# Gates loaded first, q and k in one transfer, the carried angle added on VectorE and the cap applied as a rectification on ScalarE, with new instruction orders

### What is the reference?

```python
def _attn_ref(q, k, v, a_re, a_im):            # B=4, H=8, S=768, D=48
    mag = np.sqrt(a_re * a_re + a_im * a_im)
    scale = np.minimum(mag, 0.999) / (mag + 1e-06)
    a_re_n, a_im_n = (a_re * scale, a_im * scale)
    for t in range(S):
        ar, ai = (a_re_n[:, :, t, :, None], a_im_n[:, :, t, :, None])
        new_re = ar * S_re - ai * S_im
        new_im = ar * S_im + ai * S_re
        kv = np.einsum('bhd,bhe->bhde', k[:, :, t], v[:, :, t])
        S_re, S_im = (new_re + kv, new_im)
        y[:, :, t] = np.einsum('bhd,bhde->bhe', q[:, :, t], S_re)
    return y
...
def reference(**kwargs):
    x = attn_out.transpose(0, 2, 1, 3).reshape(B * S, H * D)   # 3072 x 384
    x = _moe_ref(x=x, **moe_kwargs)     # 8 experts, the best one for each row, 384 -> 1024 -> 384
    return _moe2_ref(x=x, **moe2_kwargs)  # rows with x @ w_skip > 0 go through a second such layer
```

### What was edited?

- The transfers of gates, v, q and k are issued in a new order, the gates of (0, 0) first and batch by batch; q and k lie together in memory and come in one transfer for each (c, b).
- The cap is applied on ScalarE: relu(CAP - log), with the epsilon term added, is what is summed (the triangular matrix still holds the halves), with the exponentials' signs turned and biases that put the cap's share back. GpSimd's cap instruction is gone, and its last step of the logarithm becomes an addition.
- The carried angle is scaled and added in one VectorE instruction on one partition; GpSimd's scaling of the carry and its addition are gone.
- The reciprocal and the product after it are separate calls, the 12 small products of the biases are 2, and turn_k has one more wait.
- The lists of calls of all five engines are in another order. ScalarE's has three more table loads.

```diff
-            sp.dma_start(q_in[:, b], q[c][:, b]).then_inc(qk_loaded[b], 16)
-            sp.dma_start(k_in[:, b], k[c][:, b]).then_inc(qk_loaded[b], 16)
+            sp.dma_start(qk_in[:, b], qk[c][:, b]).then_inc(qk_loaded[b], 16)
...
+        load_gates(0, 0)
         load_v(0, 0)
+        load_qk(0, 0)
+        load_gates(0, 1)
         load_v(0, 1)
+        load_qk(0, 1)
+        load_gates(0, 2)
         load_v(0, 2)
+        load_qk(0, 2)
         load_v(0, 3)
         load_small()
-        load_gates(0)
-        load_qk(0, 0)
-        load_qk(0, 1)
-        load_qk(0, 2)
+        load_gates(0, 3)
         load_qk(0, 3)
...
-        def capped(c, b):
-
-            pool.wait_ge(logged, upto(c, b))
+        def log_magnitude(c, b):
+
+            pool.wait_ge(capped_ready, upto(c, b))
+            pool.wait_ge(eps_ready, upto(c, b))
             if c:
                 pool.wait_ge(log_cum, upto(c - 1, b))
                 pool.wait_ge(half_cum, c)
-            nc.gpsimd.tensor_scalar(loga[:, heads(b)], per_head(lns[:, b]), CAP, None, ALU.min).then_inc(capped_ready, 1)
-
-        def log_magnitude(c, b):
-            pool.wait_ge(eps_ready, upto(c, b))
-            pool.wait_ge(capped_ready, upto(c, b))
-            nc.gpsimd.tensor_tensor(loga[:, heads(b)], loga[:, heads(b)], per_head(sq[:, b, 1]),
-                                    ALU.subtract).then_inc(loga_ready, 1)
-
-        def in_radians(c):
-
-            pool.wait_ge(carry_loaded, 16 * c)
-            nc.gpsimd.tensor_scalar(carry[:], carry[:], 2.0 * math.pi, None, ALU.mult).then_inc(carry_ready, 1)
-
-        def carry_on(c, b):
-
-            pool.wait_ge(theta_ready, upto(c, b))
-            pool.wait_ge(carry_ready, c)
-            nc.gpsimd.tensor_tensor(theta[0:1, b], carry[:, b], theta[0:1, b], ALU.add).then_inc(carried, 1)
+            nc.gpsimd.tensor_tensor(loga[:, heads(b)], per_head(sq[:, b, 0]), per_head(sq[:, b, 1]),
+                                    ALU.add).then_inc(loga_ready, 1)
...
+        def capped(c, b):
+            act.wait_ge(logged, upto(c, b))
+            nc.scalar.activation(sq[:, b, 0], lns[:, b], ACT.Relu, scale=-1.0, bias=log_cap[:]).then_inc(capped_ready, 1)
+
...
-            nc.scalar.activation(grow[:, b], cum[b % 2][:, 0:GW], ACT.Exp).then_inc(grow_ready, 1)
+            nc.scalar.activation(grow[:, b], cum[b % 2][:, 0:GW], ACT.Exp, scale=-1.0, bias=cap_up[:]).then_inc(grow_ready, 1)
...
-            nc.scalar.activation(shrink[:, b], cum[b % 2][:, 0:GW], ACT.Exp, scale=-1.0).then_inc(shrink_ready, 1)
+            nc.scalar.activation(shrink[:, b], cum[b % 2][:, 0:GW], ACT.Exp, bias=cap_down[:]).then_inc(shrink_ready, 1)
...
-        def tangent(c, b):
+        def invert(c, b):
             dve.wait_ge(a_loaded[b], 16 * (c + 1))
             if c:
                 dve.wait_ge(cosine_ready, upto(c - 1, b))
             nc.vector.reciprocal(theta[:, b], a_in[:, b, 0]).then_inc(inverted, 1)
+
+        def tangent(c, b):
             dve.wait_ge(inverted, upto(c, b))
             nc.vector.tensor_tensor(theta[:, b], theta[:, b], a_in[:, b, 1], ALU.mult).then_inc(ratio_ready, 1)
+
+        def carry_on(c, b):
+
+            dve.wait_ge(theta_ready, upto(c, b))
+            dve.wait_ge(carry_loaded, 16 * c)
+            nc.vector.scalar_tensor_tensor(out=theta[0:1, b], in0=carry[:, b], scalar=2.0 * math.pi, in1=theta[0:1, b],
+                                           op0=ALU.mult, op1=ALU.add).then_inc(carried, 1)
...
-            nc.vector.tensor_tensor(qw[:].rearrange("p h d -> p (h d)"), q_in[:, b].rearrange("p h d -> p (h d)"),
+            nc.vector.tensor_tensor(qw[:].rearrange("p h d -> p (h d)"), qk_in[:, b, 0],
                                     grow[:, b], ALU.mult).then_inc(qw_ready, 1)
...
             if n > 3:
                 dve.wait_ge(u_full, n - 3)
+                dve.wait_ge(tp_full, 4 * (n - 3))
...
+        invert(0, 0)
         tangent(0, 0)
+        invert(0, 1)
+        turns(0, 0)
         tangent(0, 1)
+        invert(0, 2)
         tangent(0, 2)
+        invert(0, 3)
         tangent(0, 3)
-        turns(0, 0)
         turns(0, 1)
...
```

More of the change, by code:

```diff
@@ L277, with gated_attention @@
     cum: list
-def gated_attention(nc, ctx, prep, consts, banks, table, q, k, v, a, gate_w, modality_id, bias, rows_dram, rows2_dram):
-    NCH, CH, B, H, D = q.shape
+def gated_attention(nc, ctx, prep, consts, banks, table, qk, v, a, gate_w, modality_id, bias, rows_dram, rows2_dram):
+    NCH, CH, B, H, D = v.shape
     S = NCH * CH
@@ L403, in sp_program, with load_gates @@
     def sp_program(sp):
[L404 to L409, removed]
+        def load_gates(c, b):
+            if c:
+                sp.wait_ge(squared, upto(c - 1, b))
+                sp.wait_ge(ratio_ready, upto(c - 1, b))
+            sp.dma_start(a_in[:, b], a[c][:, b]).then_inc(a_loaded[b], 16)
         def load_qk(c, b):
@@ L454, in sp_program @@
+        load_gates(1, 1)
+        load_gates(1, 2)
         load_carry(1)
         load_fillers()
+        load_gates(1, 3)
         load_qk(1, 0)
+        load_gates(2, 0)
+        load_gates(2, 1)
         load_qk(1, 1)
         load_qk(1, 2)
+        load_v(1, 0)
+        load_gates(2, 2)
         load_qk(1, 3)
-        load_v(1, 0)
-        load_gates(2)
         load_v(1, 1)
+        load_gates(2, 3)
+        load_v(1, 2)
+        load_gates(3, 0)
+        load_gates(3, 1)
         load_carry(2)
-        load_v(1, 2)
+        load_gates(3, 2)
@@ L465, in sp_program @@
         load_qk(2, 0)
-        load_gates(3)
+        load_v(1, 3)
         load_qk(2, 1)
-        load_v(1, 3)
+        load_gates(3, 3)
+        load_v(2, 0)
         load_qk(2, 2)
-        load_v(2, 0)
+        load_carry(3)
         load_qk(2, 3)
-        load_carry(3)
+        load_gates(4, 0)
         load_v(2, 1)
-        load_gates(4)
+        load_gates(4, 1)
+        load_gates(4, 2)
+        load_gates(4, 3)
+        load_v(2, 2)
         load_qk(3, 0)
-        load_v(2, 2)
+        load_v(2, 3)
@@ L552, in biases @@
             for m in range(2):
[L553 to L556, removed]
+                nc.gpsimd.tensor_tensor(part[:, m].rearrange("p c b e -> p (c b) e"),
+                                        is_mod[:, m].rearrange("p c b -> p (c b)")[:, :, None].to_broadcast([P, NCH * B, E]),
+                                        bias_sb[:, m:m + 1, :].to_broadcast([P, NCH * B, E]), ALU.mult).then_inc(mod_ready, 1)
+            pool.wait_ge(mod_ready, 5)
             nc.gpsimd.tensor_tensor(added[:], part[:, 0], part[:, 1], ALU.add).then_inc(added_ready, 1)
@@ L844, in act_program @@
-        square(1, 0)
-        square(1, 1)
+        sine(0, 2)
         cosine(0, 2)
-        sine(0, 1)
+        sine(0, 3)
         nc.scalar.preload_act_table_set("natural_log_exp_and_others")
         growth(0, 0)
-        growth(0, 1)
         shrinkage(0, 0)
         shrinkage(0, 1)
-        square(1, 2)
-        growth(0, 2)
+        growth(0, 1)
+        shrinkage(0, 2)
+        growth(0, 2)
+        square(1, 1)
+        logarithms(0, 3)
+        logarithms(1, 0)
+        capped(0, 3)
@@ L855, in act_program @@
+        logarithms(1, 1)
+        capped(1, 0)
+        square(1, 2)
+        copy_out(0, 0, 0)
+        copy_out(0, 0, 1)
+        epsilon(0, 3)
+        epsilon(1, 0)
+        epsilon(1, 1)
+        copy_out(0, 0, 2)
+        copy_out(0, 0, 3)
         growth(0, 3)
-        shrinkage(0, 2)
         shrinkage(0, 3)
-        copy_out(0, 0, 0)
+        copy_out(0, 1, 0)
         square(1, 3)
-        logarithms(1, 0)
-        epsilon(1, 0)
-        nc.scalar.preload_act_table_set("trig_and_small")
@@ L881, in act_program @@
+        angle(1, 0)
+        keep_x(0, 0)
+        angle(1, 1)
+        capped(1, 1)
+        angle(1, 2)
+        capped(1, 2)
+        fold(0, 3)
+        copy_out(0, 1, 1)
+        square(2, 0)
+        copy_out(0, 1, 2)
+        square(2, 1)
+        copy_out(0, 1, 3)
+        square(2, 2)
+        cosine(0, 3)
+        nc.scalar.preload_act_table_set("natural_log_exp_and_others")
         logarithms(1, 3)
+        logarithms(2, 0)
         epsilon(1, 3)
-        keep_x(0, 0)
+        capped(1, 3)
@@ L884, in act_program @@
+        capped(2, 0)
+        logarithms(2, 1)
         copy_x(0, 0)
+        capped(2, 1)
+        logarithms(2, 2)
+        capped(2, 2)
+        copy_out(0, 2, 0)
+        copy_out(0, 2, 1)
+        epsilon(2, 0)
+        epsilon(2, 1)
+        copy_out(0, 2, 2)
+        epsilon(2, 2)
+        copy_out(0, 2, 3)
+        keep_x(0, 1)
         fold(1, 0)
-        copy_out(0, 2, 0)
         nc.scalar.preload_act_table_set("trig_and_small")
         cosine(1, 0)
-        sine(1, 0)
-        copy_out(0, 2, 1)
@@ L923, in act_program @@
         cosine(1, 3)
-        sine(1, 3)
-        nc.scalar.preload_act_table_set("natural_log_exp_and_others")
-        growth(1, 1)
-        copy_x(0, 2)
-        shrinkage(1, 1)
```

(417 more changed lines are left out.)

933 lines of the change are left out of this document (376 added, 557 removed).

### What did one profiled run look like?

How to read it: one execution, slowest core, us unless ns; L and a number is a source line. 1 busy time by engine, 2 the same in 40 slices (tenths; PEclk the granted TensorE clock), 3 DMA queues, 4 the chain that set the end, 5 groups by cost and what they waited for, 6 DMA issues and landing times. The chain is left out here.

```text
span 1062.0 us, 18333 instructions
## 1 busy us (share of the span) xinstructions
PE 993.4 (94%) x6758; PEld 838.5 (79%) x6758; DVE 518.1 (49%) x1577; ACT 341.8 (32%) x678; POOL 254.0 (24%) x270
## 2 busy tenths in 40 slices
PE   1688989898999799999999999999999999999995
PEld 0588879797999778788788788788787878888784
DVE  6999989888553376556556556554000000000000
ACT  5777868674643121211212212111111111111110
POOL 6767584737020111001001010011010101010010
PEclk9899889899999999999999999999999999999998
DMA  6223131312111694755567555765675556765550
GB/s 209 76 90 105 39 129 56 129 39 76 60 58 57 233 296 157 275 214 200 183 240 269 178 190 194 268 225 199 217 264 203 205 193 242 277 218 212 210 192 8
DMA packets 43736, 182.88 MB, mean 172 GB/s; under 512 B 7018, under 2 KB 26773, under 8 KB 33280
## 3 DMA queue, kind: packets, MB, share of 16 engines
q1 hardware_dynamic: 38144, 167.49, 45.6%
q0 software_dynamic: 5504, 14.22, 3.5%
HBM read 163.49 MB, written 20.92 MB: 174 GB/s over the span
## 5 line engine op out<-in xcount | busy, mean ns | idle before, releaser
L2509 PEld LDWEIGHTS cum<-e_xT,e_w_sb 128*128 128x128 f32 x2976 | 339.6, 192 | 8.8 <-issue 0.9
L2509 PE MATMUL cum<-e_xT,e_w_sb 128*128 128x128 f32 x2976 | 344.9, 276 | 0.7 <-ACT e_xT L2363 0.7
L2526 PE MATMUL sc<-e_w_sb,e_hT 128*128 128x384 f32 x992 | 330.2, 486 | 0.0
L2526 PEld LDWEIGHTS sc<-e_w_sb,e_hT 128*128 128x128 f32 x992 | 183.6, 190 | 115.0
L2367 ACT ACTIVATE e_hT<-cum 128x512 f32<-128x512 f32 x124 | 74.0, 597 | 427.3 <-PE cum L2509 427.3
L2462 DVE SCALAR_TENSOR_TENSOR e_xs_sb<-sc,e_xs_sb 128x384 f32<-128x384 f32 x31 | 19.2, 618 | 296.4 <-PE sc L2526 296.4
L2405 DVE CUSTOM_DVE_ANT_0 e_product<-e_xs_sb,e_gwb 128x384 f32<-128x384 f32 x279 | 135.8, 552 | 0.0
L2469 POOL DMA_INDIRECT rows_dram<-e_xs_sb,e_slot x31 | 33.3, 1076 | 318.1 <-DVE e_slot L2439 307.5
L2475 POOL DMA_INDIRECT out_x<-e_xs_sb,e_token x31 | 30.5, 982 | 295.0 <-DVE e_token L2460 285.2
L1771 PE MATMUL yp<-state_in,qkT 96*128 96x96 f32 x384 | 76.4, 282 | 4.8 <-DVE prob L1312 4.7
L1773 PE MATMUL yp<-v_in,prob 128*128 128x96 f32 x384 | 77.3, 284 | 0.0
(11 more groups left out here) (265 smaller groups left out, 1119.3 us busy)
## 6 DMA issues: line engine op xcount, KB each, us to landing
e_w_sb<-in_moe_w SPq DMA_DIRECT2D x80, 1536.0 KB, 6.9
e_xs_sb<-rows_dram SPq DMA_DIRECT2D x62, 193.0 KB, 5.7
a_in<-in_a SPq DMA_DIRECT2D x24, 384.0 KB, 4.6
v_in<-in_v SPq DMA_DIRECT2D x24, 192.0 KB, 2.5
q_in<-in_q SPq DMA_DIRECT2D x24, 192.0 KB, 2.4
k_in<-in_k SPq DMA_DIRECT2D x24, 192.0 KB, 2.6
rows_dram<-filler SPq DMA_DIRECT2D x20, 193.0 KB, 2.9
e_gwb<-in_moe_gates SPq DMA_DIRECT2D x1, 1728.0 KB, 9.4
```

What stands on the lines that cost most here:

```text
L2509: last = nc.tensor.matmul(hp[f // HB][:, (f % HB) * P:(f % HB + 1) * P], w1_sb[:, k % 2, c, f * P:(f + 1) * P], xT[:, g % 2, c, :], start= ...
L2526: last = nc.tensor.matmul(yp[g % 2], hT[:, f, :], w2_sb[:, k % 2, f, :], start=(f == 0), stop=(f == KF - 1))
```

### How fast was the old version?

| | before |
|---|---|
| median of 3 runs | 1064.2 us (1064.11 to 1064.77) |
| the profiled execution | 1063.69 us, span 1062.0 us |
| PE busy | 993.4 us (94%) |
| DVE busy | 518.1 us (49%) |
| ACT busy | 341.8 us (32%) |
| POOL busy | 254.0 us (24%) |
| mean granted TensorE clock | 0.974 |
| last attention instruction on PE before the experts' first | 360.6 us |
| first matmul on PE | 22.04 us |

### Faster or slower?

Faster: a run takes 3.2% less time than it did.

| | before | after |
|---|---|---|
| median | 1064.15 us (4 runs) | 1030.08 us (1027.97 to 1032.02, 4 runs) |
| ratio, 95% interval | | 0.9683 [0.9659, 0.9708] |
| span of the profiled execution | 1062.0 us | 1026.1 us (its time 1027.97 us) |
| TensorE busy / not busy | 993.4 / 68.6 us | 980.6 / 45.5 us |
| mean granted TensorE clock | 0.974 | 0.991 |

The change is faster by 34 us. All of it was won in the attention: the experts begin 36.3 us earlier and take as long as before. TensorE runs the same 6758 matmuls in 12.8 us less busy time and 23.1 us less idle time.

A forecast was written before the change was run, and what follows sets the result against it. VectorE was taken to bound the attention's first 200 us, TensorE the time from 300 us on. The terms 5 + 20 - 12 - 2, about 11 us, plus 2 for the new orders gave 13 us, 1051 us; range 1039 to 1062 us.

The forecast's parts named there:

- The experts' time: Expert layers after the attention: they start earlier, but their roughly 690 us stay as they are.
- Start, 5 us: Kernel start: gates issued at 0.8 us instead of 4.15 us let VectorE's first reciprocal begin sooner, saving 5 us.
- Contention, minus 20 us: VectorE's SBUF multiplies in the attention: taking 80 us off GpSimd removes half of their 39 us excess, saving 20 us.
- the forecast's premise that VectorE's work sets the time of the first 200 us: Attention, first 200 us: VectorE, not TensorE, sets the time; VectorE busy 22.8 of 25 us between 75 and 100 us.
- Carried additions, 12 us: VectorE in the attention: it gains 20 additions, at most 0.62 us each, costing 12 us.
- ScalarE, 2 us: ScalarE: 24 rectifications and three table loads, 16 us, mostly in idle time in late chunks; only 2 us charged, for loads.
- the new orders should let TensorE begin before 22 us and recover 2 more: TensorE's start: the re-ordered calls let it begin before 22 us, saving 2 us more.
- The rival: Attention: multiplies owe little to removed work, VectorE's 12 us stand, ScalarE's 16 us bind, only start won: 1070 us; slower 0.10.

### Why the gain was more than twice the forecast

The forecast was 13 us, to 1051 us; 34 us were measured, to 1030 us, outside of the range of 1039 to 1062 us. The direction, and the terms for the start, the contention and the added work, were right for the edits that they name; the term for the new orders was far too small, and what it acts on, TensorE's waits past the start and the slower clock behind them, was missed. The experts' time stayed as it was, as forecast (699.7 and 700.0 us).

**The main cause** is that the moved arithmetic and the new orders together, and neither alone, take away most of TensorE's waits and of its time at the slow clock in the attention. Up to the experts' first transpose TensorE was idle 6.1 us less in the first 50 us and 17.4 us less after them, and busy 12.7 us less. In medians:

| | old orders and loads | new orders and loads |
|---|---|---|
| cap and carry on GpSimd | 1064.2 us | 1072.5 us |
| cap on ScalarE, carry on VectorE | 1055.3 us | 1030.1 us |

Moving the arithmetic alone gave 8.9 us, the new orders and loads alone lost 8.3 us, both gave 34 us (by the ratios to the kernel before, measured beside each, 10, 7 and 34 us). With all of the change but the four engines' orders the kernel took 1057.2 us, with a ratio to before of 0.9951 against 0.9683 for all of it: those orders are worth 0.0268 of 1064 us, about 28 us, where the rest of the change is in place. That kernel also has q and k in one transfer and 2 products of the biases instead of 12, and shows no gain from them. The old load order put back into the changed kernel gave 0.9819, so that the loads are worth about 14 us there.

**Start, 5 us: right in size.** Issuing the first gates at 0.8 us let VectorE begin at 4.03 us instead of 10.01 us, and that edit alone gave 5.3 us. It is not a free-standing term, though: with the moved arithmetic, the whole new load order and the old engine orders nothing was added (0.9951 against 0.9903 without the loads, intervals that overlap), as ScalarE's old list squared the last gates before it did the first angle.

**Contention, minus 20 us: right for the moved work.** With the arithmetic alone moved, VectorE's five kinds of multiply with both operands in SBUF fell from 124.1 to 106.3 us, by 17.8 us; with the whole change they fell to 94.9 us, by 29.2 us. One of them, the multiply of q by its weights (qw), with GpSimd's scaling of the carry beside it, had taken 3.57 us where 0.55 is its undisturbed time. The multiply that masks the scores, which reads one operand from PSUM, did not move (684 and 686 ns in the mean). The Trainium skill's GPSIMD Engine Reference, section 1, says that GpSimd shares its SBUF interfaces with VectorE, with contention for, among others, VectorE instructions that have two inputs in SBUF; by both kinds of row the trace agrees. Dummy instructions of the removed kinds, put on GpSimd in the changed kernel and awaited by nobody, cost 10.9 us (9.5 us by the ratios) and took the qw multiply from 0.607 to 0.773 us, so that GpSimd's activity alone carries a part of the effect. But VectorE's net saving over the whole change is 22.6 us, less than the 34 us won: the forecast's premise that VectorE's work sets the time of the first 200 us cannot account for the rest.

**Carried additions, 12 us, and ScalarE, 2 us: borne out in the main.** The 20 additions took 11.7 us. The rectifications took 14.5 us, and ScalarE did not become the limit: past 50 us TensorE's waits for it sum to 3.7 us, against 4.1 us before. The 2 us for the table loads were not measured apart. For the three terms of moved arithmetic 20 - 12 - 2 = 6 us were forecast, and that part alone gave 8.9 us.

**The failed step is "the new orders should let TensorE begin before 22 us and recover 2 more".** It treated the orders as a remainder of 2 us and looked for their worth at the start. TensorE did begin earlier, with a first pair of matmuls at 8.45 us and the next ones at 20.04 us, but most of the gain lies later. Before the change TensorE waited at the chunks' borders, and three such waits can be followed back to GpSimd, which was nearly full there: 2.65 us near 100 us for a carried addition behind the scaling of the carry; 2.41 us near 149 us for VectorE's mask, after a multiply of 0.96 us had taken 2.43 us beside GpSimd; and 3.49 us near 200 us for a copy of ScalarE, which had waited 3.84 us for GpSimd's logarithms. From 100 to 110 us TensorE got through 33 matmuls instead of some 89. All its waits from 50 us to the experts came to some 24 us before and 8 us after.

Then came the cost that the sum left out altogether. The granted clock fell to 0.50, which is 1.2 GHz instead of 2.4 GHz, at each of the three waits or right behind it, for about 10, 10 and 7 us; in stretches of 10 us the mean is 0.59, 0.51 and 0.71. After the change it is 1.00 from 50 to 1000 us. For the same 6758 matmuls TensorE was busy 12.8 us less and idle 23.1 us less; the second is the waits, and the first fits the slower clock given back. In the changed kernel with the old load order it is seen in the other direction: in a wait of 8.15 us for ScalarE the clock falls to 0.50, stays there for 13 us after the wait has ended, and the time is 13 us above that of the changed kernel. The Trainium skill's "TensorE: Matmul & The Clock Gate", Part 1, says that the gate sets one of two rates by how busy the engine has lately been. With 0.50 and 1.00 as the two levels, and each of these dips at or behind a wait, the traces agree. The rows of the first 20 us are not read so: after the change they say 1.00 where a first pair of 384-column matmuls took 1.62 us, as such a pair did at 0.50 (1.65 us) and not as at the full clock (0.81 us).

**The rival** of the prediction, that the stretched multiplies owe little to the removed work and ScalarE's 16 us bind, did not come about: moving the arithmetic made the old orders faster, not slower. Its terms, 1064 - 5 + 12, also make 1071 us with nothing added for those 16 us.

What stays open: which engine's order carries most. The lists of the four engines depend on one another, and no run here had one of them alone. Nor was the clock changed by itself; that its dips follow from the waits, and that they make up most of the 12.8 us, is read from their order in time and not shown by a run. In the changed kernel with the arithmetic put back, which took 1072.5 us, the carried additions stand where VectorE did them, and a better place on GpSimd was not tried.

### What carries over to other kernels?

Where a change moves work and also re-orders all engines, a sum of separate terms can miss most of the effect (here 8.9 us and a loss of 8.3 us alone, 34 us together): look for the stretches of 10 us in which the limiting engine thins out, name what fills the others there, and ask whether the moved work was it. Add to each such stretch what a slower clock costs behind it, taken from rows at either level. What a load order is worth depends on the engine orders beside it (here some 14 us beside the new ones and nothing beside the old), so neither is judged alone.

### What was not expected of the hardware?

A one-partition instruction on GpSimd takes as long as a full one: among the dummy instructions a scaling of 1x384 took 1.270 us in the mean and a cap of 128x384 took 1.273 us. It holds VectorE up as well: beside the scaling of 1x1536 (4.67 us) a multiply of 0.55 us took 3.35 us. Even a conversion of 128x4 values on VectorE, with one input and 0.17 us in its median, took 3.15 us once in the kernel before, where GpSimd did three sums back to back in 2.89 us; after the change its longest was 0.172 us. A dip of the clock lasts past the wait in which it begins: with a wait of 8.15 us TensorE had the lower rate for 17 us, 13 of them after the wait.
